# A buffer of its own for one operand sum, computed in an earlier stage of a fused attention and two-MLP kernel

## What was changed

The third operand's sum, x12 minus the sum `s`, was written in place over x12, which is also operand 2, so it had to wait until the low part of operand 2 was taken; it stood at step s = 16 of the output stages. Now it has a buffer `x_sum3` of its own (3072 bytes of each partition) and no longer waits for that low part. For the passes with attention it is issued at u = 11, the last unit stage, right after the second sum; for the others it keeps its place. The space comes from the scratch of the DMAs that GpSimd issues, cut from 4096 to 1024 bytes of each partition.

```diff
@@ -254,6 +254,7 @@
         x_sum5 = sb("x_sum5", [P, 2, N])
+        x_sum3 = sb("x_sum3", [P, 2, N])
@@ -424,7 +425,9 @@
             if i == 5:
                 return x_sum5[:, :, :]
-            return x_raw[:, {7: 2, 1: 0, 6: 4, 4: 3, 2: 1, 3: 1}[i]]
+            if i == 3:
+                return x_sum3[:, :, :]
+            return x_raw[:, {7: 2, 1: 0, 6: 4, 4: 3, 2: 1}[i]]
@@ -1555,9 +1558,10 @@
                 if n == 3:
-                    dve.wait_ge(combo_sum, sums_of_x(p, 2))
-                    dve.wait_ge(combo_lo_ready, combos(p, combo_order(p).index(2)))
-                    dve.tensor_tensor(a12, a12, s, op=ALU.subtract).then_inc(combo_sum, 1)
+                    dve.wait_ge(combo_sum, sums_of_x(p, 1))
+                    if p:
+                        dve.wait_ge(combo_lo_ready, combos(p - 1, combo_order(p - 1).index(3)))
+                    dve.tensor_tensor(x_sum3[:, :, :], a12, s, op=ALU.subtract).then_inc(combo_sum, 1)
@@ -1801,6 +1805,7 @@
                     if attends and u == 11:
                         x_sum(p + 1, 2)
+                        x_sum(p + 1, 3)
                 add22(p, 11)
@@ -1820,7 +1825,7 @@
-                    if s == 16:
+                    if s == 16 and not attends:
                         x_sum(p + 1, 3)
@@ -1936,7 +1941,7 @@
-    nc = bacc.Bacc("TRN2", target_bir_lowering=False, num_devices=1, dynamic_dma_scratch_size=4096)
+    nc = bacc.Bacc("TRN2", target_bir_lowering=False, num_devices=1, dynamic_dma_scratch_size=1024)
```

## The program it belongs to

```python
# q, k, v: (8, 8, 576, 64), float32
scores = scale * matmul(q_chunk, k_chunk.T)      # chunks of 64 positions
attn = exp(scores - max) / (sum + 1e-9)
x = (attn @ v_chunk)                             # as rows: 4608 x 512

# first MLP, d_ff = 1536
x = (sigmoid(x @ w_gate) * (x @ w_val)) @ w_out

# second MLP, d_ff = 2048
h = x @ w_in
g = where(h >= 1, h, where(h <= -1, 0, (h + 1)**2 / 4))
out = g @ w_out2
```

## Where the time went without the edit

| what | value |
|---|---|
| median of three runs | 1609.92 us |
| profiled execution: time, span | 1608.01 us, 1606.2 us |
| TensorE matmul busy | 1589.9 us, 99% of the span |
| VectorE busy | 1113.1 us, 69% |
| ScalarE busy | 788.6 us, 49% |
| GpSimd busy | 503.0 us, 31%, all of it in the first 22 of 40 slices |
| TensorE granted clock | 9 tenths or more in all 40 slices |
| DMA, mean | 305 GB/s; GpSimd's software queue 37.76 MB in 12032 packets, 6.2% of the DMA engines' span |

### Its profile

How to read it: one execution, slowest core, us unless ns; L and a number is a source line. 1 busy time by engine, 2 the same in 40 slices (tenths; PEclk the granted TensorE clock), 3 DMA queues, 4 the chain that set the end, 5 groups by cost and what they waited for, 6 DMA issues and landing times.

```text
span 1606.2 us, 29225 instructions
## 1 busy us (share of the span) xinstructions
PE 1589.9 (99%) x11174; PEld 1564.3 (97%) x11174; DVE 1113.1 (69%) x1612; ACT 788.6 (49%) x1269; POOL 503.0 (31%) x722
## 2 busy tenths in 40 slices
PE   9999999999999999999999999999999999999999
PEld 8999999999999999999999999999999999999999
DVE  4644656756785786669357488578688588587685
ACT  2322334534353444445234475575575575565663
POOL 7778844015665666567553000000000000000000
PEclk9999999999999999999999999999999999999999
DMA  9989899799899999989998888788788788788775
GB/s 307 311 282 335 275 377 362 269 314 355 305 354 368 354 325 358 367 307 331 351 352 305 275 302 285 255 299 278 263 304 276 261 311 269 262 315 259 257 284 171
DMA packets 135882, 489.51 MB, mean 305 GB/s; under 512 B 14528, under 2 KB 56256, under 8 KB 106688
## 3 DMA queue, kind: packets, MB, share of 16 engines
q1 hardware_dynamic: 106528, 417.24, 74.1%
q0 software_dynamic: 12032, 37.76, 6.2%
q10 hardware_dynamic: 17184, 32.64, 5.8%
HBM read 406.32 MB, written 81.26 MB: 304 GB/s over the span
## 4 chain that ended last, share of the span: by engine, by line
PE 81%; DMA 8%; POOL 6%; DVE 3%; issue 2%; SPq 1%; ACT 0%; POOLq 0%; ACTq 0%; DVEq 0%
PE banks L915 16%; PE banks L917 15%; PE banks L916 15%; PE banks L937 11%; PE banks L939 11%; PE banks L938 11%; DMA stage_ab<-w_gate_dram 3%; DMA ring<-w_in_split 2%; POOL weights L682 2%; POOL prep_early L731 1%; DMA w_in_split<-prep_early 1%; PE banks L769 1%; DMA w_in_split<-prep_x 1%; POOL weights L680 1%; DVE split_lo L1689 1%
## 5 line engine op out<-in xcount | busy, mean ns | idle before, releaser
L915 PE MATMUL banks<-combo_hi,ring 128*128 128x384 f32 x1512 | 512.7, 339 | 4.6 <-DMA ring<-w_in_split 3.7
L917 PE MATMUL banks<-combo_hi,ring 128*128 128x384 f32 x1512 | 505.7, 334 | 0.0
L916 PE MATMUL banks<-combo_lo,ring 128*128 128x384 f32 x1512 | 505.3, 334 | 0.0
L937 PE MATMUL banks<-split_hi,ring 128*128 128x384 f32 x1092 | 365.4, 335 | 2.1 <-DVE split_lo L1689 2.1
L939 PE MATMUL banks<-split_hi,ring 128*128 128x384 f32 x1092 | 364.9, 334 | 0.0
L938 PE MATMUL banks<-split_lo,ring 128*128 128x384 f32 x1092 | 364.9, 334 | 0.0
L915 PEld LDWEIGHTS banks<-combo_hi,ring 128*128 128x128 f32 x1512 | 283.8, 188 | 8.8 <-DMA ring<-w_in_split 4.9
L916 PEld LDWEIGHTS banks<-combo_lo,ring 128*128 128x128 f32 x1512 | 284.0, 188 | 0.0
L917 PEld LDWEIGHTS banks<-combo_hi,ring 128*128 128x128 f32 x1512 | 283.8, 188 | 0.0
L1204 ACT ACTIVATE chain<-banks 128x384 f32<-128x384 f32 x324 | 157.8, 489 | 252.0 <-PE banks L917 250.9
L1689 DVE TENSOR_TENSOR split_lo<-g,split_hi 128x768 fp32r<-128x768 f32 x219 | 219.3, 1009 | 38.6 <-ACT split_hi L1281 37.2
(11 more groups left out here) (137 smaller groups left out, 2171.8 us busy)
## 6 DMA issues: line engine op xcount, KB each, us to landing
ring<-w_out_split SPq DMA_DIRECT2D x119, 1024.0 KB, 6.0
ring<-w_in_split SPq DMA_DIRECT2D x108, 1024.0 KB, 6.8
ring<-w_in_split SPq DMA_DIRECT2D x108, 768.0 KB, 8.0
ring<-w_out_split SPq DMA_DIRECT2D x35, 512.0 KB, 6.3
tile_in<-q_k_dram ACTq DMA_DIRECT2D x43, 384.0 KB, 7.2
w_in_split<-weights SPq DMA_DIRECT2D x36, 256.0 KB, 4.3
x_raw<-x_scratch SPq DMA_DIRECT2D x24, 384.0 KB, 7.1
out_dram<-y SPq DMA_DIRECT2D x23, 384.0 KB, 6.3
```

The source lines that it names most:

```text
L915: pe.matmul(ps, w_lo, hi, start=first and k == 0, stop=False, skip_group_check=more)
L916: pe.matmul(ps, w_hi, lo, start=False, stop=False, skip_group_check=more)
L917: last = pe.matmul(ps, w_hi, hi, start=False, stop=k == 1, skip_group_check=more)
L937: pe.matmul(ps[:, j, :], w_lo, hi, start=first and k == 0, stop=False, skip_group_check=more)
```

## Timing with the edit

About level: a run takes 0.38% more time than it did.

The changed kernel takes 1615.9 us against 1609.92 us before, medians of 11 runs each; the ratio is 1.0038 with a 95% interval of 1.0022 to 1.0054, so it is slower by 3.5 to 8.7 us. The scatter is as large as the effect: the runs of the changed kernel lie between 1610.71 and 1622.39 us, those of the kernel before between 1605.43 and 1614.16 us. The span of the profiled execution is 1612.4 us (before 1606.2).

What follows compares the result with a forecast made beforehand. The prediction took TensorE to bound the kernel; 3 times 0.87 us gave 2.6 us, 3 to 4 with stretched instructions, and nothing from pass 0, freed VectorE time or scratch. It forecast 1612.8 us, range 1609.5 to 1616.5 us.

Steps and rivals of the forecast that it cites:

- only its few waits at the change from units to output stages matter: First-MLP passes 1 to 4: TensorE, busy 99% of the span, waits for low parts of g five times, 2.1 us in all.
- pass 0 has 1.3 us of slack and pays nothing: Pass 0, addition to end of low part: 12.0 us against 14.3 in pass 3 with 0.93 waiting, so no cost.
- passes 1 to 3 pay 0.87 us each: VectorE's chain at unit 11: the moved sum pushes it, and so TensorE, by 0.87 us in each of these passes.
- "3 to 4" that was forecast with stretched instructions: Passes 1 to 3: 2.6 us in sum, 3 to 4 us where instructions take longer with GpSimd running alongside.
- freed VectorE time later brings nothing: Late output stages, which the sum leaves: no wait of TensorE ends there, so no gain.
- the likeliest case: Whole kernel: time within 0.3% of before, given 79%; slower by over 0.3% got 16%, faster by over 0.3% got 5%.
- the smaller scratch costs nothing: GpSimd's DMAs: few transfers are under way at once, so the cut scratch should add no time.
- the strongest case against the forecast: Pass 5: smaller scratch stalls GpSimd at DMA issues, prepared weights come late, TensorE stands; about 1620 us, no separate chance given.

## Review

### Why the time rose, and where the prediction was right and where not

**The main cause is the place of the moved sum.** With the third sum put back to its late place, and the own buffer, the small scratch and the addresses left as changed, the kernel took 1611.28 us, 1.0003 (0.9987 to 1.002) of the kernel before; with the sum at its new place it took 1615.9 us, 1.0038 (1.0022 to 1.0054). The instruction stands in a nearly unbroken chain of VectorE for whose end TensorE waits. The cause rests on these times and on those with more instructions at the same place (next point). The waits themselves point the same way, but prove little: TensorE waited for the low parts of g for 2.1 us before, 4.7 us after and 2.9 us with the sum back, while in the profiled executions of four further kernels with 1024 bytes of scratch, in which nothing lengthened this chain, it waited 3.7 to 5.0 us. The intervals of the two kernels just miss each other, so that the place costs time is shown, and how much of the 6.0 us it is, only roughly.

**That TensorE bounds the kernel, and that only its few waits at the change from units to output stages matter: right.** Three more VectorE instructions per change of stages at this place, added to the changed kernel, took the time to 1628.2 us, 1.0114 (1.0087 to 1.0142) of the kernel before; the same three at the late place, with the sum there too, 1614.09 us, 1.0020 (1.0003 to 1.0037). Four such instructions at this place, with nothing else of the change, took 1625.5 us, 1.0092 (1.0065 to 1.0119).

**That pass 0 has 1.3 us of slack and pays nothing: right.** From the addition to the last output sum of the pass it took 51.0 us in the profiled executions before and after. With four VectorE instructions more at that place TensorE did wait in pass 0, for 1.7 us, and the stretch grew to 53.2 us; 4 times 0.87 less 1.3 is 2.2 us.

**That passes 1 to 3 pay 0.87 us each: not shown pass by pass; the sums agree by luck.** The waits for low parts rose by 2.6 us, which is 3 times 0.87, but by 1.7 us in pass 1, 1.1 us in pass 2 and 0.1 us in pass 3, the very pass on whose rows the forecast was built, with 0.2 us less in pass 4. In passes 1 to 4 together the profile after is 3.9 us longer, inside the "3 to 4" that was forecast with stretched instructions, but as 3.7, 2.5, -1.9 and -0.4 us, in part through waits for attention tiles and weights. The moved sum took 1.49, 0.95 and 1.15 us in passes 1, 2 and 3. VectorE's other instructions in the chain varied by as much: one low part in pass 3 took 1.97 us before and 1.03 us after. That work at this place is paid in all three passes is seen with three more instructions there: the waits for low parts were then 2.9, 3.7 and 2.8 us, against 2.1, 1.6 and 1.0 us.

**That freed VectorE time later brings nothing: right, as far as the runs go.** With the sum and three more instructions at the late place the kernel took 1614.09 us, 1.0020 (1.0003 to 1.0037) of the kernel before; with the sum alone there 1.0003 (0.9987 to 1.0020). Three instructions make no difference there that can be told from scatter, so the one that was taken away had nothing to give.

**The size: too small, by the medians.** The forecast was 2.9 us, measured were 6.0 us (3.5 to 8.7), and the likeliest case, a difference within 0.3%, was missed by the estimate of 0.38%, though the interval reaches into it and the range of 1609.5 to 1616.5 us held the time. Which term was too small is not settled. The two kernels that differ in nothing but the place lie 0.35% apart (1.0038 against 1.0003), 5.6 us, more than the 2.6 to 4 of the forecast, but their intervals allow much less. With three more instructions there each further one cost 1.0 us at each change of stages, not 0.87. For these the runs show what the forecast did not reckon with: TensorE's clock. A longer wait can cost more than its own length, since the granted clock was at 0.50 for 3.4 us beside a wait of 2.35 us and for 6.8 us beside one of 2.84 us; by the mean granted clock, 0.997 against 0.9986, this is an estimated 2.6 of 12.3 us. For the change itself the clock explains little: 0.9986 in its runs and 0.9992 with the sum back, an estimated 1.0 us. In the profiled executions only 2.4 us of the 6.2 us between the spans are longer waits. Of the rest, 1.7 us arise in the first 14 us, ahead of anything that was changed. How much of the 6.0 us of the medians is the small scratch or scatter is the last point.

**That the smaller scratch costs nothing: not refuted, not shown.** Five kernels with 1024 bytes (the scratch alone changed; the same with all addresses kept; the change with the sum put back; that with three more instructions there; and the change with the second sum moved into a gap ahead of the chain) took 1.0023, 1.0004, 1.0003, 1.0020 and 1.0019 of the kernel before. Their mean is 1.0014, or 2.2 us, but two of them are at zero, among them the one with all addresses kept and one with all addresses moved, so neither size nor addresses order them. Up to some 2 us of the 6 may thus come from the small scratch or from scatter; this stays open. The reason that the forecast gave for it, that few of GpSimd's transfers are under way at once, holds with little to spare: at 1024 bytes GpSimd stood 0.6 to 2.0 us at its issues, at 4096 bytes not at all. With nothing but the scratch cut to 512 bytes it stood 39.3 us, its weights came late for pass 5, just as the strongest case against the forecast had it for 1024 bytes, and the kernel took 1619.69 us, 1.0047 (1.0029 to 1.0065). At 1024 bytes GpSimd's last store is issued between 856 and 871 us, as before (863.33 us).

### What to carry to other kernels

When an engine is off the bottleneck on average (VectorE is busy for 69% here), look at where the bottleneck engine waits for it. An instruction moved ahead of that point costs about its own length at every such place that has no slack left, even if it comes from a place where it cost nothing; twelve of the same instructions cost 12 us at one place and at most a few at another. Do not read such a cost from one profile: the same wait came to between 2.1 and 5.0 us in six kernels, with 4096 or 1024 bytes of scratch, whose chain had not been lengthened. Adding the same work several times over at the place in question gives a difference that stands clear of the scatter. An early place needs an idle gap in which the data are ready; whether that would have saved the loss here is not shown (with one of the two sums in a gap the ratio was 1.0019, 1.0001 to 1.0036). Before cutting a buffer for DMAs to make room, measure one size below the one that is wanted: at 512 bytes the kernel took 0.47% more than before, at 1024 bytes between 0 and 0.2%, and the first waits at GpSimd's issues were visible at 1024.

### What the runs showed of the hardware that was not expected

The smaller the descriptor scratch of GpSimd's DMAs, the longer GpSimd stood ahead of them here. The issue instruction itself takes 0.56 us at 4096, 1024 and 512 bytes; what grows is GpSimd's idle time ahead of transfers, put down to "issue": 0, 0.6 to 2.0 and 39.3 us. The 112 stores of prepared weights have 29.0 us of gaps ahead of them in both kernels with 4096 bytes and 31.7 us in all seven with 1024. The Trainium skill, page "DMA: Bandwidth & Descriptors", section on SWDGE, HWDGE and iDMA, says that these descriptors are written by GpSimd into rings in SBUF, while those of the other queues are not; the trace agrees with it, since SyncE, which issues TensorE's weight loads, has no wait put down to "issue" in the 512-byte kernel, while GpSimd has.

TensorE's granted clock fell to 0.50 (1.2 GHz) 14 times in the ten profiled executions, the last microseconds aside, for 3.4 or 6.8 us, and each time beside a wait of TensorE of 1.8 us or more; waits of 2.15 and 2.49 us elsewhere went without it. The runs of one program differ with it: in 64 executions of the kernel before, the 17 with a mean granted clock of 1.000 had a median of 1608.4 us, the 16 with 0.998 or 0.997 one of 1615.1 us.

VectorE's instructions on 128x768 with two SBUF inputs take 0.95 us in pass 0's change of stages, where GpSimd is idle, and up to 1.97 us in those of passes 1 to 3, where GpSimd works: after the change, the chain from the addition to the fourth low part is 12.6 us long in pass 0 and 15.9, 15.0 and 13.9 us in passes 1, 2 and 3. The reductions with a single input stayed at 934 to 947 ns in all four. The DMA engines were busier there too (0.79 to 0.94 against 0.68 to 0.71 in pass 0), and no run here separates the two. The Trainium skill, page "SBUF — State Buffer", section "SBUF: two separate sides", has VectorE and GpSimd share a port pair that a VectorE instruction with two SBUF inputs and a GpSimd instruction that reads SBUF can only hold one after the other; both durations agree with it.

Executions of one and the same program differ by 12 us here (the changed kernel, 1610.71 to 1622.39 us; the kernel before in one set of rounds, 1606.32 to 1618.92 us), and part of that arises early: the addition at the change of stages in pass 0, ahead of which these kernels do nearly the same, began anywhere from 287.7 to 294.1 us in their profiled executions.
